# Seven products instead of eight for the output matmuls of a second MLP (attention and two MLPs, fp32)

**Trace summary.** How to read it: one execution, slowest core, us unless ns; L and a number is a source line. 1 busy time by engine, 2 the same in 40 slices (tenths; PEclk the granted TensorE clock), 3 DMA queues, 4 the chain that set the end, 5 groups by cost and what they waited for, 6 DMA issues and landing times.

```text
span 1007.9 us, 15152 instructions
## 1 busy us (share of the span) xinstructions
PE 994.4 (99%) x5742; PEld 922.8 (92%) x5742; DVE 667.1 (66%) x1062; ACT 466.4 (46%) x965; POOL 267.8 (27%) x262
## 2 busy tenths in 40 slices
PE   8999999989999999999999999999999999999998
PEld 7999999888999999999999999989988998889887
DVE  7888888869887744446544458788766555654453
ACT  6999999854433432114231126534443223333232
POOL 3677588865630000000000041234100100000000
PEclk9999999999999999999999999999999999999999
DMA  6455555538869585555555543767777555465532
GB/s 148 119 120 129 118 126 124 172 108 327 325 251 339 201 327 224 194 188 209 219 209 188 188 178 137 251 249 248 258 277 251 189 184 201 158 251 195 185 121 104
DMA packets 95575, 201.33 MB, mean 200 GB/s; under 512 B 62096, under 2 KB 72336, under 8 KB 82576
## 3 DMA queue, kind: packets, MB, share of 16 engines
q1 hardware_dynamic: 94448, 200.11, 57.1%
q10 hardware_dynamic: 1056, 0.26, 0.1%
HBM read 139.46 MB, written 56.17 MB: 194 GB/s over the span
## 4 chain that ended last, share of the span: by engine, by line
PE 75%; DVE 0%; issue 0%
PE ps_h L1050 41%; PE ps_y L1096 20%; PE ps_y L1077 14%; DVE X L1761 0%; DVE Wh L1556 0%; DVE y_sb L1780 0%; DVE kept L1524 0%
## 5 line engine op out<-in xcount | busy, mean ns | idle before, releaser
L1050 PE MATMUL ps_h<-xs_hi,Wh 128*128 128x384 f32 x1680 | 432.7, 338 | 4.2 <-DVE X L1543 1.8
L1050 PEld LDWEIGHTS ps_h<-xs_hi,Wh 128*128 128x128 f32 x1680 | 303.8, 188 | 28.6 <-DVE X L1543 2.5
L1096 PE MATMUL ps_y<-Wo,u_hi 128*128 128x512 f32 x576 | 179.1, 392 | 0.0
L1050 PE MATMUL ps_h<-xs_lo_t,Wh 128*128 128x384 f32 x480 | 161.8, 337 | 0.0
L1077 PE MATMUL ps_y<-u_hi,Wo 128*128 128x512 f32 (+1 forms) x576 | 143.8, 336 | 0.0
L1323 ACT ACTIVATE X<-X 128x768 f32<-128x768 f32 x84 | 70.8, 843 | 151.3 <-DVE X L1539 115.7
L1050 PE MATMUL ps_h<-xs_lo_b,Wh 128*128 128x384 f32 x360 | 121.0, 336 | 0.0
L1295 ACT ACTIVATE kept<-ps_h 128x384 f32<-128x384 f32 x60 | 29.0, 484 | 195.6 <-PE ps_h L1050 195.6
L1096 PEld LDWEIGHTS ps_y<-Wo,u_hi 128*128 128x128 f32 x576 | 105.8, 188 | 12.0
L1096 PE MATMUL ps_y<-Wo,u_lo 128*128 128x512 f32 x288 | 114.2, 397 | 0.0
L1077 PEld LDWEIGHTS ps_y<-u_hi,Wo 128*128 128x128 f32 x576 | 101.1, 188 | 7.0 <-issue 0.2
(11 more groups left out here) (102 smaller groups left out, 1668.8 us busy)
## 6 DMA issues: line engine op xcount, KB each, us to landing
Wh<-wh_kept SPq DMA_DIRECT2D x40, 1792.0 KB, 7.3
wh_kept<-Wh SPq DMA_DIRECT2D x19, 1792.0 KB, 9.3
Wo<-wo_kept SPq DMA_DIRECT2D x28, 1024.0 KB, 5.5
wo_kept<-Wo SPq DMA_DIRECT2D x14, 1024.0 KB, 6.6
raw<-in_moe_w_out SPq DMA_DIRECT2D x14, 512.0 KB, 4.2
o_sum<-o_both SPq DMA_DIRECT2D x32, 144.0 KB, 2.5
rcp_cols<-rcp_rows SPq DMA_DIRECT2D x32, 144.0 KB, 3.3
k_nat<-in_k SPq DMA_DIRECT2D x32, 128.0 KB, 2.6
```

The source lines that it names most:

```text
L1050: last = pe.matmul(bank(m, b), slot[:, part, w, kt, :], moving, start=first and kt == 0 and j == 0, stop=kt == 1 and j == 2, skip_group_ch ...
L1096: last = pe.matmul(ps_y[:, t * BANK:(t + 1) * BANK], u[r % 2][:, f, toks], slot[:, part, f, :], start=first_in_chunk(r) and f == 1 and j == 0,
```

**Timings so far.**

| | us |
|---|---|
| median of 3 runs (lowest to highest) | 1009.48 (1008.0 to 1011.1) |
| profiled execution, its own time | 1009.69 |
| span of its trace | 1007.9 |
| TensorE busy | 994.4 (99%) |
| VectorE / ScalarE / GpSimd busy | 667.1 (66%) / 466.4 (46%) / 267.8 (27%) |
| granted TensorE clock | 0.998 |

**Reference program.**

```python
def _moe_ref(x, w_gate, w_val, w_out):            # first MLP, d_ff = 1536
    g = x @ w_gate
    silu = g * (1.0 / (1.0 + np.exp(-g)))
    return silu * (x @ w_val) @ w_out

def _moe2_ref(x, w_in, w_out):                    # second MLP, d_ff = 2048
    h = x @ w_in
    g = np.where(h > 0.0, h, np.exp(np.minimum(h, 0.0)) - 1.0)
    return g @ w_out

def reference(q, k, v, ...):
    attn_out = _attn_ref(q, k, v)                 # 4 x 8 heads, 576 x 64, block-causal softmax
    x = attn_out.transpose(0, 2, 1, 3).reshape(2304, 512)
    return _moe2_ref(_moe_ref(x, ...), ...)
```

**Patch.** In the second and third chunk of the second MLP, 13 of the 16 pairs (`seven(r)`) make their outputs by seven block products too: activation blocks of 128 x 384 tokens and weight blocks of 128 x 256, each product three tiles of 128 x 256. The last pair of the second chunk (`THROUGH`) and the last two pairs of the third stay plain.

- Products 1 and 6 and two tiles of product 5 stay in PSUM over a chunk, in banks 0 to 3. The other tiles go through banks 4 and 5 in turn, in nine units of 256 or 512 columns, and VectorE adds each unit to a running sum in SBUF (`stream`). At the end of a chunk ScalarE and VectorE take out the resident banks, and GpSimd combines the sums (`mix_first`, `mix_last`).
- GpSimd makes the four sums of activation blocks (`u_sums`) and five of the low parts; VectorE makes two low parts of 384 columns in place of two of 768. ScalarE makes seven high parts of 384 columns.
- In the first chunk GpSimd makes the weight sums and their low parts (`out_sums`, `t_lo`), ScalarE the high parts, and they are kept in DRAM (1 MB a pair); later chunks fetch them (`fetch_t`).
- VectorE keeps its activation, minimum included. `kept` has one buffer instead of two, and where the second chunk ends GpSimd makes the low parts of the last two blocks of x.

```diff
+        SEVEN = PAIRS1 + NP2
+        P1, P2, P3, P4, P5, P6, P7 = range(1, 8)
+        UA11, UA12, UA22, US1, US2, US3, US4 = range(7)
+        WB11, WB21, WB22, WT1, WT2, WT3, WT4 = range(7)
+        FACTORS = {P1: (UA11, WB11), P2: (UA12, WB21), P3: (US4, WB22), P4: (UA22, WT4), P5: (US1, WT1),
+                   P6: (US2, WT2), P7: (US3, WT3)}
+        EARLY7 = ((P2, 0), (P1, 0), (P2, 1), (P1, 1), (P2, 2), (P1, 2))
+        LATE7 = ((P3, 0), (P3, 1), (P5, 0), (P3, 2), (P5, 1), (P4, 0), (P4, 1), (P6, 0), (P4, 2), (P5, 2), (P6, 1),
+                 (P6, 2), (P7, 0), (P7, 1), (P7, 2))
+        TILES7 = EARLY7 + LATE7
+        UNITS = ((P2, 0, 1), (P2, 2, 2), (P3, 0, 1), (P3, 2, 2), (P4, 0, 1), (P4, 2, 2), (P5, 2, 2), (P7, 0, 1),
+                 (P7, 2, 2))
+        NU = len(UNITS)
+        STAYS = {P1: 0, P6: 3 * OH, P5: 6 * OH}
+        OPENS = ((P1, 0), (P1, 2), (P6, 1), (P5, 0))
+        ROW_OF = {P2: 0, P3: 1, P4: 2, P7: 3}
+        T_AT = {WT1: (0, 0), WT4: (0, 1), WT2: (1, 0), WT3: (1, 1)}
+        T_LAST = ((P5, 2), (P7, 2))
+        UA_ORDER = (UA12, UA22, UA11)
+        US_ORDER = (US1, US3, US2, US4)
+        LAST_BANK = (0, 3, 4, 5, 1, 2)
+        THROUGH = SEVEN + NP2 - 1
+        def seven(r):
+            return SEVEN <= r < FPAIRS - 2 and r != THROUGH
+        def sevens(r):
+            return sum(seven(i) for i in range(r))
...
+        def u_full(r, x):
+            if x >= US1:
+                return val[:, :, :].rearrange("p f t -> p (f t)")[:, (x - US1) * HC:(x - US1 + 1) * HC]
+            return u_quarter(r, *{UA11: (0, 0), UA12: (0, 1), UA22: (1, 1)}[x])
+        def u_factor(r, x, part):
+            if x >= US2:
+                return us_flat[2 * (r % 2) + part][:, x - US2, :]
+            f, i = {UA11: (0, 0), UA12: (1, 0), UA22: (1, 1), US1: (0, 1)}[x]
+            return (u_hi, u_lo)[part][r % 2][:, f, i * HC:(i + 1) * HC]
+        def o_factor(r, x, part):
+            if x >= WT1:
+                half, i = T_AT[x]
+                return Wt[:, half, part, i, :]
+            f, j = {WB11: (0, 0), WB21: (1, 0), WB22: (1, 1)}[x]
+            return Wo[r % 2][:, part, f, j * OH:(j + 1) * OH]
...
+        def unit_no(r, j):
+            return NU * sevens(r) + (TT if r > THROUGH else 0) + j
+        def y_row(c, row):
+            return X[:, row, (c - 1) * CH:c * CH]
+        def y_place(c, p, t, end):
+            if p == P5:
+                return p5_sb(c)[:, t * OH:end * OH]
+            return y_row(c, ROW_OF[p])[:, t * OH:end * OH]
...
+            def fetch_t(r):
+                if not seven(r):
+                    return
+                if r == SEVEN:
+                    at_least(sp, t_kept, 16 * NP2)
+                    at_least(sp, w_split, 2 * NP1 + NP2)
+                for half in range(2):
+                    if r > SEVEN:
+                        at_least(sp, out_done, tile_at(r - 1 if seven(r - 1) else r - 2, *T_LAST[half]))
+                    sp.dma_start(Wt[:, half, :, :, :].rearrange("p a s n -> p (a s n)").bitcast(FP32),
+                                 wt_kept[pair_of(r), :, half * 4 * OH:(half + 1) * 4 * OH]).then_inc(wt_in[half], 16)
...
+            def out_sums(r):
+                if r < PAIRS1 or not splits(r):
+                    return
+                u, i, to = unit_at["out", r], r - PAIRS1, w_sums(r - PAIRS1)
+                tile = raw_of(u)
+                b11, b12, b21, b22 = (tile[:, f, j * OH:(j + 1) * OH] for f in range(2) for j in range(2))
+                gp.wait_ge(raw_in[u % NRAW], 16 * (u // NRAW + 1))
+                if i == 0:
+                    at_least(gp, u_done, 2 * PAIRS1)
+                elif i > 1:
+                    at_least(gp, t_split, i - 1)
+                gp.tensor_tensor(to[:, 0, 0, :], b12, b11, ALU.subtract).then_inc(t_summed, 1)
+                gp.tensor_tensor(to[:, 1, 1, :], b22, b12, ALU.subtract).then_inc(t_summed, 1)
+                gp.wait_ge(t_summed, 4 * i + 1)
+                gp.tensor_tensor(to[:, 1, 0, :], b22, to[:, 0, 0, :], ALU.subtract).then_inc(t_summed, 1)
+                gp.wait_ge(t_summed, 4 * i + 3)
+                gp.tensor_tensor(to[:, 0, 1, :], b21, to[:, 1, 0, :], ALU.subtract).then_inc(t_summed, 1)
+            def t_lo(r):
+                if r < PAIRS1 or not splits(r):
+                    return
+                gp.wait_ge(t_hi_done, r - PAIRS1 + 1)
+                gp.tensor_tensor(Wt_made[:, :, 1, :, :], w_sums(r - PAIRS1), Wt_made[:, :, 0, :, :].bitcast(FP32), ALU.subtract)\
+                    .then_inc(t_split, 1)
+            def u_sums(r):
+                if not seven(r):
+                    return
+                k = sevens(r)
+                gp.wait_ge(u_done, 2 * r + 2)
+                if k == 0:
+                    at_least(gp, t_split, NP2)
+                else:
+                    at_least(gp, us_lo_done, 4 * k)
+                gp.tensor_tensor(u_full(r, US1), u_quarter(r, 1, 0), u_quarter(r, 1, 1), ALU.add).then_inc(us_summed, 1)
+                gp.tensor_tensor(u_full(r, US3), u_quarter(r, 0, 0), u_quarter(r, 1, 0), ALU.subtract).then_inc(us_summed, 1)
+                gp.wait_ge(ua_hi_done, 3 * k + 3)
+                gp.tensor_tensor(u_factor(r, UA11, 1), u_full(r, UA11), u_factor(r, UA11, 0).bitcast(FP32), ALU.subtract)\
+                    .then_inc(ua11_split, 1)
+                gp.wait_ge(us_summed, 4 * k + 1)
+                gp.tensor_tensor(u_full(r, US2), u_full(r, US1), u_quarter(r, 0, 0), ALU.subtract).then_inc(us_summed, 1)
+                gp.wait_ge(us_summed, 4 * k + 3)
+                gp.tensor_tensor(u_full(r, US4), u_quarter(r, 0, 1), u_full(r, US2), ALU.subtract).then_inc(us_summed, 1)
+                if k == 1:
+                    at_least(gp, y_free, 32)
+                for i, x in enumerate(US_ORDER):
+                    gp.wait_ge(us_hi_done, 4 * k + i + 1)
+                    gp.tensor_tensor(u_factor(r, x, 1), u_full(r, x), u_factor(r, x, 0).bitcast(FP32), ALU.subtract)\
+                        .then_inc(us_lo_done, 1)
...
+            def out7(r, p, t):
+                u, w = FACTORS[p]
+                k, c = sevens(r), chunk_of(r)
+                at_least(pe, wo_in[r % 2], 16 * out_fetched_by(r))
+                if w >= WT1:
+                    at_least(pe, wt_in[T_AT[w][0]], 16 * (k + 1))
+                if u >= US1:
+                    at_least(pe, us_lo_done, 4 * k + US_ORDER.index(u) + 1)
+                elif u == UA11:
+                    at_least(pe, ua11_split, k + 1)
+                else:
+                    at_least(pe, ua_lo_done, 2 * k + UA_ORDER.index(u) + 1)
+                if p in STAYS and (p, t) != (P5, 2):
+                    to = stays(p, t, t + 1)
+                    opens = first_in_chunk(r) and (p, t) in OPENS
+                    closes = r == last7(c)
+                    if first_in_chunk(r) and k == 0:
+                        for b in range(4):
+                            at_least(pe, y2_sb[b], 1)
+                    elif first_in_chunk(r):
+                        at_least(pe, stay_copied, 2)
+                        at_least(pe, stay_added, 1)
+                else:
+                    j = next(j for j, (q, t0, t1) in enumerate(UNITS) if q == p and t0 <= t <= t1)
+                    n, t0 = unit_no(r, j), UNITS[j][1]
+                    at = (4 + n % 2) * BANK + (t - t0) * OH
+                    to, opens, closes = ps_y[:, at:at + OH], t == t0, True
+                    if n < 2:
+                        at_least(pe, y2_sb[4 + n], 1)
+                    else:
+                        at_least(pe, streamed, n - 1)
+                for j, (a, b) in enumerate(((0, 0), (0, 1), (1, 0))):
+                    last = pe.matmul(to, u_factor(r, u, a)[:, t * P:(t + 1) * P], o_factor(r, w, b),
+                                     start=opens and j == 0, stop=closes and j == 2, skip_group_check=True)
+                last.then_inc(out_done, 1)
...
+            def ua_to_hi(r, x):
+                if not seven(r):
+                    return
+                act.wait_ge(u_done, 2 * r + (2 if x == UA11 else 1))
+                at_least(act, out_done, outs_before(r - 1))
+                act.activation(u_factor(r, x, 0), u_full(r, x), ACT.Copy).then_inc(ua_hi_done, 1)
+            def us_to_hi(r, x):
+                if not seven(r):
+                    return
+                at_least(act, out_done, outs_before(r - 1))
+                if r < SEVEN + 2:
+                    at_least(act, w_split, 2 * NP1 + NP2)
+                    at_least(act, wo_split, NP1 + NP2)
+                    at_least(act, t_split, NP2)
+                act.wait_ge(us_summed, 4 * sevens(r) + US_ORDER.index(x) + 1)
+                act.activation(u_factor(r, x, 0), u_full(r, x), ACT.Copy).then_inc(us_hi_done, 1)
+            def t_to_hi(r):
+                i = r - PAIRS1
+                if i > 0:
+                    act.wait_ge(t_kept, 16 * i)
+                act.wait_ge(t_summed, 4 * i + 4)
```

(154 more changed lines are left out.)

231 lines of the change are left out of this document (187 added, 44 removed).

**Forecast.** The prediction took TensorE to bound the kernel where the change acts: 1009.5 us, less 13.7 us for fewer output columns, plus 2.8 us for waits, gave 998.6 us, between 994 and 1008.

**Outcome.** Change in run time: +0.61%.

| | before | after |
|---|---|---|
| median, us (lowest to highest) | 1008.95 (1008.0 to 1011.1, 4 runs) | 1015.78 (1013.6 to 1016.76, 4 runs) |
| ratio to before, 95% interval | | 1.0061 (1.0049 to 1.0073) |
| profiled execution, its own time / span, us | 1009.69 / 1007.9 | 1013.6 / 1011.6 |

A forecast was written before the change was run, and what follows sets the result against it.

The forecast's parts named there:

- TensorE sets the pace where the change acts: Second MLP, 800 to 911 us: TensorE busy for all 111.00 us, VectorE for 62.56, ScalarE for 36.85, GpSimd for 3.71.
- Fewer columns save 1.05 us in each of 13 pairs: Output matmuls of 13 second-MLP pairs: 36 of 512 columns become 63 of 256, 8.40 to 7.35 us; 13.7 us go.
- VectorE's load would be 12.9 of 14.8 us in a pair: Altered pairs: VectorE's 8.9 us gains an estimated 4.8 us for nine PSUM units and loses 0.8 us.
- GpSimd's nine operations in one chain fit in the pair: Altered pairs: nine 384-column operations take 8.4 us, can begin some 4 us in, needed about 15.8 us after the start.
- VectorE and GpSimd each fit in a pair's time, so 2.8 us for waits is enough: Second MLP: both fit closely; 2.8 us allowed for bank turns, splits of x at chunk ends and first-chunk weight sums.
- The rival of the prediction, late drains in every pair with 1.5 us of wait each: Altered pairs: late VectorE drains or GpSimd chain cost 19.5 us, outweighing 13.7 us; 1015 us; chance of slower 0.09.

**Why the prediction was wrong.**

The change made the kernel 6.8 us slower (1015.78 us against 1008.95 us; ratio 1.0061, 1.0049 to 1.0073). The main cause is GpSimd's new work on SBUF: while it runs, VectorE's operations whose inputs lie in SBUF are held up, VectorE comes late with splits, activations and drains at the chunk ends and in the first chunk, and TensorE waits. With GpSimd's new work cut to 8 columns (all but the first two sums of each kind), and everything else of the change in place, the kernel took 1001.92 us, 6.9 us below the 1008.8 us of the kernel before beside it; so that work costs 13.9 us by the medians, give or take 2, and 11.4 us by the steps of the traces. The change saves TensorE 11.7 us.

- **TensorE sets the pace where the change acts: right inside a chunk only.** There it is busy for all 44.00 us of 804 to 848 us after the change as well; at the end of the second chunk it is busy for 12.21 of 15.00 us, and VectorE for 14.57.
- **Fewer columns save 1.05 us in each of 13 pairs: the mechanism right, the size a little off.** A pair without waits went from 15.69 to 14.79 us, 0.90 us, 11.7 us in all instead of 13.7. The prediction counted 0.70 and 0.35 us for three matmuls of 512 and 256 columns; the trace after shows six of 512 in 1.39 us and nine of 256 in 1.07 us, by which a pair's outputs go from 8.34 to 7.49 us, 0.85 us less.
- **VectorE's load would be 12.9 of 14.8 us in a pair: right.** It is busy for 37.39 of 44.00 us, 12.6 of 14.8.
- **GpSimd's nine operations in one chain fit in the pair: right inside a chunk.** They took 1.01 to 1.34 us as a rule, not 0.93, and four pairs in a row went at 14.79 to 14.83 us with no wait.
- **VectorE and GpSimd each fit in a pair's time, so 2.8 us for waits is enough: this step failed.** The waits came to 14.9 us. They were allowed for as if the two engines were independent and each only had to stay under its pair's time. They are not. TensorE waits for VectorE's results (4.8 us of its waits are for drains), and VectorE is held up beside GpSimd: its minimum takes 0.55 us alone and up to 2.19 beside GpSimd, its second step (two SBUF inputs) 0.96 alone and up to 2.49, and two splits of the weights 1.01 and 1.22 us alone and 3.47 and 2.87 us beside it. Additions of 384 columns with one input in PSUM kept 0.54 to 0.56 us throughout. The prediction had taken VectorE's price from just such an operation.
- **Where the waits lie.** With the weight sums of the first chunk cut, 4.9 us went (1010.9 us; 3.0 us by the steps of the trace); the weight splits there are what TensorE waits for, 1.66 us at once. With the combining of the sums and the two splits of x at the chunk ends cut, 9.9 us went (1005.9 us; 7.9 us by the steps). The prediction named the chunk ends and the weight sums as places to allow for, but its 2.8 us for them were worked out from no row; the twelve combining additions of 768 columns and the chunk's last activations were not put side by side.
- **The rival of the prediction, late drains in every pair with 1.5 us of wait each, gave 1015 us, close to the 1015.78 us measured, by luck.** Steady pairs wait for nothing. With the drains cut to 8 columns the kernel still took 1012.71 us, and step for step most waits were there. They have a small share where VectorE is dense: near the end of the second chunk one pair went from 16.13 to 15.07 us without them, and with GpSimd's work cut instead a wait of 1.0 us for a drain was left there, in a stretch in which VectorE works without a pause and is not held up.
- **DMA is not it.** With 7 MB of the new stores left out the first chunk's waits were the same and the kernel took 1014.71 us, which is within the spread of 1015.78 us; and the 1001.92 us were reached with all of the new transfers.
- **The mechanism alone.** The old kernel, with nothing but additions of these sizes on GpSimd in the first chunk, went from 1008.46 to 1011.75 us (ratio 1.0029, 1.0018 to 1.0041) and showed the same lengthened operations and the same wait of TensorE, 1.67 us for the split of the weights.

The prediction could have seen it. In the old kernel the minimum has a mean of 795 ns over a late stretch, and in its first chunk, beside GpSimd's `x_sum` subtraction and weight sums, it stands at 1.84 us, and the operation behind it at 1.38 us:

```profile
677.80 1.84 DVE L1766 TENSOR_SCALAR X<-X 128x768 f32<-128x768 f32 x1
679.67 1.38 DVE L1768 SCALAR_TENSOR_TENSOR X<-X 128x768 f32<-128x768 f32 x1
```

The Trainium skill, "SBUF — State Buffer", section "Who interferes with whom", states the rule behind this: VectorE and GpSimd share one pair of SBUF ports, which is an exclusive lock. A VectorE instruction with two SBUF inputs contends for it with a GpSimd instruction that reads SBUF, and so does one in a mode that uses both ports, where the one that came first keeps the pair to its end and the other stands still; a VectorE instruction with at most one SBUF input outside such a mode does not contend. The trace agrees for the two-input operations and for the readers of PSUM: a VectorE operation of 0.96 us that starts 0.49 us after a GpSimd addition (916.09 to 918.26 us) ends at 919.07 us, 0.81 us after it, and the PSUM readers keep their time. The minimum has one SBUF input and is held up too (0.55 to 2.19 us); by this rule it would be in a mode with both ports, which no run here shows.

What stays open: the spans of the two profiled executions differ by 3.7 us (0.9 behind the last matmul and 3.2 in the second MLP, less 0.4 ahead of it) and their own times by 3.9 us; the other 2.9 of the 6.8 us lie between these executions and the medians. Of the 0.9 us behind the last matmul (4.5 us from its start to the end of the span instead of 3.6) the cause was not tried. It is there with GpSimd's additions cut too, so it belongs to something else; VectorE now adds all six last tiles, 4.12 us one after another, where ScalarE and VectorE took turns in copying them before.

**What to carry to other kernels.**

GpSimd is no free engine beside a VectorE that works on SBUF: an addition moved to it or added on it lengthens VectorE's overlapping operations on SBUF, here from 0.96 to 2.49 us beside additions of about 2 us, and only those with an input in PSUM kept their time. So price such a change with the durations that VectorE's operations have beside GpSimd (compare the shortest and the mean of a group: 0.55 and 0.80 us for the minimum in the kernel before), and look at the crowded pairs, chunk ends and first chunk, one by one; the average pair, at 85% of VectorE, told nothing of 14.9 us of waits. The list of what TensorE waited for names VectorE and ScalarE, and GpSimd, the cause, not once. Keep GpSimd's work away from the operations that a waiting matmul hangs on: here the work at the chunk ends alone was worth 9.9 us.

**What the runs showed of the hardware.**

- A held-up VectorE operation shows no idle time: the wait is inside its own duration (2.49 us instead of 0.96, with no idle time ahead of it), and "what ended the wait" names nothing. Only the duration of the same form elsewhere gives it away.
- Behind some waits TensorE's granted clock fell from 2.4 GHz to 1.2 GHz for a while. With the weight sums cut, behind a wait of 2.07 us (the window from 997 to 999 us has no matmul and a clock of 1.00; the column behind GpSimd's is the granted clock, a mean of the two levels):

```profile
999.00:1002.00 3.00, 2.99 (x9) 2.37 (x10) 1.38 (x2) 0.00 (x0) 0.00 (x0) 0.70 0.00 0
1002.00:1004.00 2.00, 2.00 (x7) 1.60 (x6) 1.15 (x2) 0.00 (x0) 0.00 (x0) 0.60 0.78 262
```

  Matmuls of 512 columns stepped 0.43 us instead of 0.23 there, and the last step took 33.17 us instead of 31.58. At the end of the second chunk the same trace has slow matmuls from 866 to 870 us, and the one with the stores cut from 873 to 877 us, behind a wait each; that step took 19.69 and 19.86 us there instead of 18.96. In the change's own trace the waits at these places, of 2.08 and 2.17 us, were followed by a clock of 1.00. Why it fell in some executions alone is open. The profiled execution of the change had a mean clock of 1.000 and a span of 1011.6 us, its three other ones 0.997, 0.996 and 0.998 and spans of 1014.7, 1013.5 and 1013.9 us. That fits the 2.2 us by which the median lies above the profiled execution, so part of the 6.8 us may be lost in this way; where the clock fell in those executions no trace shows.
